# First head pair of a top-k attention and MoE kernel: k loaded through ScalarE's queue into its own PSUM banks, ones multiplied during the loads, first four tiles with 128 contraction rows

**Profile.** How to read it: one execution, slowest core, us unless ns; L and a number is a source line. 1 busy time by engine, 2 the same in 40 slices (tenths; PEclk the granted TensorE clock), 3 DMA queues, 4 the chain that set the end, 5 groups by cost and what they waited for, 6 DMA issues and landing times. The chain is left out here.

```text
span 450.5 us, 8693 instructions
## 1 busy us (share of the span) xinstructions
PE 396.5 (88%) x2769; PEld 341.6 (76%) x2769; DVE 286.2 (64%) x1399; ACT 238.4 (53%) x428; POOL 232.8 (52%) x225
## 2 busy tenths in 40 slices
PE   2986779989799799897788999999999999999993
PEld 1553547867587687686677888878899999999792
DVE  2599999999999999999899966501020202122210
ACT  2233468987887888888798883123112122131320
POOL 4045468889889789899899814302011101020310
PEclk9999977999999999999999999999999999999998
DMA  4213142033060240232100108968999776777400
GB/s 104 55 41 66 26 123 55 1 68 108 8 167 2 46 129 0 67 127 94 28 1 2 28 3 276 360 224 259 393 320 327 244 261 207 254 255 242 174 22 21
DMA packets 56354, 58.44 MB, mean 130 GB/s; under 512 B 37102, under 2 KB 37102, under 8 KB 56304
## 3 DMA queue, kind: packets, MB, share of 16 engines
q1 hardware_dynamic: 54128, 53.10, 38.1%
q0 software_dynamic: 2176, 4.73, 2.9%
HBM read 45.99 MB, written 13.92 MB: 133 GB/s over the span
## 5 line engine op out<-in xcount | busy, mean ns | idle before, releaser
L515 POOL TENSOR_TENSOR rest<-below,scores 128x576 f32<-128x576 f32 x69 | 96.2, 1411 | 45.0 <-DVE below L1239 45.0
L705 PE MATMUL ps_o<-v_aug,pT 128*128 128x128 f32 (+2 forms) x800 | 100.9, 275 | 0.7 <-ACT pT L1050 0.7
L705 PEld LDWEIGHTS ps_o<-v_aug,pT 128*128 128x128 f32 (+1 forms) x800 | 93.9, 181 | 2.2 <-issue 1.3
L520 POOL TENSOR_TENSOR probs<-scores,probs 128x576 f32<-128x576 f32 x66 | 93.0, 1426 | 1.0 <-ACT probs L1026 1.0
L1140 ACT ACTIVATE scores<-ps_s 128x288 f32<-128x288 f32 x64 | 26.1, 411 | 104.8 <-PE ps_s L943 102.0
L1174 DVE MAX8 cand<-scores 128x8 f32<-128x96 f32 x432 | 72.4, 241 | 12.1 <-ACT scores L1000 12.0
L676 PE MATMUL ps_t<-ident,probs 128*128 128x128 f32 x360 | 54.7, 284 | 21.1 <-ACT pT L1050 15.2
L676 PEld LDWEIGHTS ps_t<-ident,probs 128*128 128x128 f32 x360 | 39.4, 143 | 36.2 <-issue 19.9
L943 PE MATMUL ps_s<-scores 128*128 128x192 f32 (+3 forms) x448 | 66.5, 306 | 0.0
L943 PEld LDWEIGHTS ps_s<-scores 128*128 128x128 f32 x448 | 64.4, 191 | 1.0 <-issue 0.7
L584 POOL DMA_INDIRECT out_dram<-yo,numbers x15 | 13.8, 919 | 96.7 <-DVE yo L1515 77.8
(11 more groups left out here) (156 smaller groups left out, 399.4 us busy)
## 6 DMA issues: line engine op xcount, KB each, us to landing
w_sb<-in_moe_w_dram SPq DMA_DIRECT2D x9, 2048.0 KB
scores<-in_moe_w_dram SPq DMA_DIRECT2D x7, 2048.0 KB, 13.0
dispatched<-empty SPq DMA_DIRECT2D x18, 257.0 KB, 4.0
scores<-dispatched SPq DMA_DIRECT2D x21, 192.8 KB
out_dram<-empty SPq DMA_DIRECT2D x9, 256.0 KB, 2.6
q_nat<-in_q_dram SPq DMA_DIRECT2D x16, 128.0 KB, 2.4
k_nat<-in_k_dram SPq DMA_DIRECT2D x16, 128.0 KB, 2.4
v_aug<-in_v_dram SPq DMA_DIRECT2D x16, 128.0 KB, 2.4
```

What stands on the lines that cost most here:

```text
L515: nc.gpsimd.tensor_tensor(rest[:, n % 3, :], below[:, n % 3, :], score_tile(n), ALU.mult).then_inc(rest_ready, 1)
L520: nc.gpsimd.tensor_tensor(probs[:, n % PROBS, 0:S], score_tile(n), probs[:, n % PROBS, 0:S], ALU.subtract).then_inc(masked_ready, 1)
L705: last = nc.tensor.matmul(dst, lhs, v_aug[:, g % 2, c, h, 0:width], start=(c == 0), stop=(c == TT - 1))
```

**Timings so far.**

- time, median of 3 runs: 451.02 us (449.84 to 452.30)
- profiled execution, span: 450.5 us
- TensorE busy: 396.5 us (88%)
- VectorE busy: 286.2 us (64%)
- ScalarE busy: 238.4 us (53%)
- GpSimd busy: 232.8 us (52%)

**Task.**

```
scores = matmul(q, k.T) / sqrt(D)               # q, k, v: (2, 8, 576, 64) float32
kth    = the 32nd largest score of each row
attn   = softmax(scores where scores >= kth)
x      = matmul(attn, v), laid out as 1152 rows of 512
logits = x @ w_gate                             # 8 experts, top 1, capacity 288
h      = relu(rows of an expert @ w1[e])        # w1: (8, 512, 1024)
y      = h @ w2[e]                              # w2: (8, 1024, 512)
out    = gate probability * y, back at its row  # float32
```

**Change tried.** For the first pair alone, q is still loaded by SyncE's queue, and k by ScalarE's. TensorE does 44 matmuls of a 128x128 bf16 tile of ones into a score bank that nobody reads, then transposes q into ps_t and k into the second pair of score banks (XR), each when its own load is there. ScalarE copies 64 rows of q into lone_q, a stretch of a probs buffer whose other 64 rows VectorE has set to zero, and then all of q into qT; VectorE copies k into kT. The score matmuls of the first four tiles (head 0) take lone_q and all 128 rows of kT, where before they took 64 rows of both. The semaphores of the later pairs are renumbered.

```diff
--- before.py
+++ after.py
@@ -36,6 +36,7 @@
     LEAD = 22
     HELD = 30
     NEXT = 6
+    WAKE = 44
     CHOSEN = 18
     PAIRWISE = PAIRS - 2
     CHECKS = PAIRWISE + 3 * (PAIRS - PAIRWISE)
@@ -189,6 +190,7 @@
         o_slots = [ps_o[:, h, 0:TT * WIDE].rearrange("p (t d) -> p t d", t=TT) for h in range(2)]
 
         XR = ps_s[:, 1].rearrange("p h s -> p (h s)")
+        lone_q = probs[:, 0, 0:FULL * P]
         LOG = [ps_o[:, 0, SPARE + n % 2 * TT * E:SPARE + (n % 2 + 1) * TT * E].rearrange("p (t e) -> p t e", t=TT)
                for n in range(CH)]
         LOG += [ps_s[:, 0, 0, n * TT * E:(n + 1) * TT * E].rearrange("p (t e) -> p t e", t=TT) for n in range(VOTED - CH)]
@@ -212,6 +214,12 @@
         votes_kept = sem("votes_kept")
         votes_placed = sem("votes_placed")
         voted_ready = sem("voted_ready")
+        q_first_loaded = sem("q_first_loaded")
+        k_first_loaded = sem("k_first_loaded")
+        q_first_in_psum = sem("q_first_in_psum")
+        k_first_in_psum = sem("k_first_in_psum")
+        lone_clean = sem("lone_clean")
+        lone_ready = sem("lone_ready")
         qk_loaded = sem("qk_loaded")
         v_loaded = [sem("v_loaded0"), sem("v_loaded1")]
         qkT_in_psum = sem("qkT_in_psum")
@@ -342,8 +350,11 @@
                     sp.dma_start(dst[0:TAIL, FULL, h, 0:D], head[FULL * P:S, :]).then_inc(signal, 16)
 
             def load_qk(g):
-                if g > 0:
-                    sp.wait_ge(qkT_in_psum, 2 * g)
+                if g > 1:
+                    sp.wait_ge(qkT_in_psum, 2 * (g - 1))
+                else:
+                    sp.wait_ge(q_first_in_psum, 1)
+                    sp.wait_ge(k_first_in_psum, 1)
                 load_heads(g, q_h, q_nat, qk_loaded)
                 load_heads(g, k_h, k_nat, qk_loaded)
 
@@ -357,7 +368,7 @@
                 sp.wait_ge(bad_found, g + 1)
                 sp.dma_start(bad_row[0:1, :], bad[:, :]).then_inc(bad_gathered, 16)
 
-            load_qk(0)
+            load_heads(0, q_h, q_nat, q_first_loaded)
             sp.wait_ge(consts_ready, 6)
             load_v(0)
             load_v(1)
@@ -601,25 +612,40 @@
 
         @block.tensor
         def _(pe):
-            def transpose_nat(nat):
+            def transpose_nat(nat, turned, done):
 
                 for t in range(TT):
-                    last = nc.tensor.transpose(ps_t[:, t * P:(t + 1) * P], nat[:, t, :, :].rearrange("p h d -> p (h d)"),
+                    last = nc.tensor.transpose(turned[:, t * P:(t + 1) * P], nat[:, t, :, :].rearrange("p h d -> p (h d)"),
                                                ident[:, :])
-                last.then_inc(qkT_in_psum, 1)
+                last.then_inc(done, 1)
+
+            def wake(n):
+
+                pe.wait_ge(consts_ready, 2)
+                for _ in range(n):
+                    nc.tensor.matmul(ps_s[:, 0, 0, 0:P], ones[:, :], ones[:, :], start=True, stop=True)
+
+            def first_transposes():
+
+                pe.wait_ge(consts_ready, 4)
+                pe.wait_ge(psum_clean, 1)
+                pe.wait_ge(pads_zero, 2)
+                pe.wait_ge(q_first_loaded, LOADS // 2)
+                transpose_nat(q_nat, ps_t, q_first_in_psum)
+                pe.wait_ge(k_first_loaded, LOADS // 2)
+                transpose_nat(k_nat, XR, k_first_in_psum)
 
             def load_and_transpose(g, transposed):
                 if g == 3:
                     pe.wait_ge(votes_kept, 4)
 
-                pe.wait_ge(qk_loaded, LOADS * (g + 1))
+                pe.wait_ge(qk_loaded, LOADS * g)
                 if transposed > 0:
                     pe.wait_ge(pT_copied, transposed)
-                if g > 0:
-                    pe.wait_ge(nat_copied, 2 * g)
-                transpose_nat(q_nat)
+                pe.wait_ge(nat_copied, 2 * g)
+                transpose_nat(q_nat, ps_t, qkT_in_psum)
                 pe.wait_ge(nat_copied, 2 * g + 1)
-                transpose_nat(k_nat)
+                transpose_nat(k_nat, ps_t, qkT_in_psum)
 
             def qk_first(t):
 
@@ -630,6 +656,9 @@
                     for h in heads_of(t):
                         r = FULL if t == FULL else t - h * (FULL + 1)
                         dst = ps_s[h * TAIL:(h + 1) * TAIL, t % 2, half, 0:HALF] if t == FULL else ps_s[:, t % 2, half, 0:HALF]
+                        if t < FULL:
+                            last = nc.tensor.matmul(dst, lone_q[:, t * P:(t + 1) * P], kT[:, 0, keys], start=True, stop=True)
+                            continue
                         last = nc.tensor.matmul(dst, qT[h * D:(h + 1) * D, 0, r * P:min(S, (r + 1) * P)],
                                                 kT[h * D:(h + 1) * D, 0, keys], start=True, stop=True)
                 last.then_inc(s_in_psum, 1)
@@ -680,6 +709,7 @@
                 g, t = divmod(n, TILES)
                 pe.wait_ge(pT_copied, n + 1)
                 if n == 0:
+                    pe.wait_ge(psum_clean, 2)
                     pe.wait_ge(pads_zero, 6)
                 if t == 0:
 
@@ -773,15 +803,16 @@
                     nc.tensor.matmul(RANK, ones[:, :], r_hot[:, 0, t, :].unsqueeze(1).to_broadcast([P, TT + 1, E]),
                                      start=t == 0, stop=False)
 
-            pe.wait_ge(consts_ready, 4)
-            pe.wait_ge(psum_clean, 2)
-            pe.wait_ge(pads_zero, 2)
-            load_and_transpose(0, 0)
+            wake(WAKE)
+            first_transposes()
             naturals = 1
             for s in range(ALL + LEAD + 4):
                 if s < ALL:
                     if s < TILES:
                         if s == 0:
+                            pe.wait_ge(lone_clean, 1)
+                            pe.wait_ge(lone_ready, 2)
+                        if s == FULL:
                             pe.wait_ge(nat_copied, 2)
                         qk_first(s)
                     elif s % TILES == TILES - 1:
@@ -1005,8 +1036,8 @@
                 nc.scalar.activation(dst, ps_t[:, 0:S], ACT.Copy).then_inc(nat_copied, 1)
 
             def copy_pair(g):
-                copy_nat(2 * g + 1, qT[:, g % 2, :])
-                copy_nat(2 * g + 2, kT[:, g % 2, :])
+                copy_nat(2 * g - 1, qT[:, g % 2, :])
+                copy_nat(2 * g, kT[:, g % 2, :])
 
             def edges(i, g, tiles):
                 act.wait_ge(thr_checked, i + 1)
@@ -1078,7 +1109,14 @@
                 act.wait_ge(dif_ready, b + 1)
                 nc.scalar.activation(r_exp[:, :, :], r_dif[:, :, :], ACT.Exp).then_inc(rexp_ready, 1)
 
-            copy_pair(0)
+            for h in range(2):
+                head = k_h[h]
+                act.dma_start(k_nat[:, 0:FULL, h, 0:D],
+                              head[0:FULL * P, :].rearrange("(t p) d -> p t d", p=P)).then_inc(k_first_loaded, 16)
+                act.dma_start(k_nat[0:TAIL, FULL, h, 0:D], head[FULL * P:S, :]).then_inc(k_first_loaded, 16)
+            act.wait_ge(q_first_in_psum, 1)
+            nc.scalar.activation(lone_q[0:D, :], ps_t[0:D, 0:FULL * P], ACT.Copy).then_inc(lone_ready, 1)
+            nc.scalar.activation(qT[:, 0, :], ps_t[:, 0:S], ACT.Copy).then_inc(nat_copied, 2)
             for s in range(ALL + LEAD + 4):
                 p = s - LEAD
                 turned = TURNED.get(p - 5, -1)
@@ -1428,6 +1466,7 @@
 
             nc.vector.memset(q_nat[TAIL:P, FULL], 0.0).then_inc(pads_zero, 1)
             nc.vector.memset(k_nat[TAIL:P, FULL], 0.0).then_inc(pads_zero, 1)
+            nc.vector.memset(lone_q[D:P, :], 0.0).then_inc(lone_clean, 1)
             nc.vector.memset(ps_t[:, :], 0.0).then_inc(psum_clean, 1)
             nc.vector.memset(wg_heads[:, :, :, :], 0.0).then_inc(wg_clean, 1)
             nc.vector.memset(r_hot[:, :, TT, :], 0.0)
@@ -1436,6 +1475,8 @@
                 for e, width in enumerate(widths):
                     nc.vector.memset(limit[:, n, e:e + 1], float(E * width + E) + (BOOST / (e + 1) if e < 2 else 0.0)).then_inc(limits_ready, 1)
             dve.wait_ge(consts_ready, 4)
+            dve.wait_ge(k_first_in_psum, 1)
+            nc.vector.tensor_copy(kT[:, 0, :], XR[:, 0:S]).then_inc(lone_ready, 1)
             for m in range(GROUPS + 1):
                 if m < GROUPS:
                     found = candidates(m)
```

**After the run.** Run time went down by 1.4%.

The changed kernel takes 446.19 us (median of 4 runs, 444.26 to 446.51) against 451.66 us before (4 runs; the first three of them had the median of 451.02 us); the ratio on record is 0.9863 with a 95% interval of 0.9837 to 0.9889 (the two medians alone divide to 0.9879). In a second comparison, on another occasion, it was 446.60 against 451.24 us, 0.9893 (0.9860 to 0.9927). The profiled execution's span goes from 450.5 to 444.5 us.

A forecast was written before the change was run, and what follows sets the result against it. VectorE's top-k search was taken to bound the attention (busy 48.80 of 50 us). Four savings at its start, 1.5 + 1.5 + 1 + 1.6 = 5.6 us, led to a forecast of 445.5 us, range 443.2 to 449.2 us.

The forecast's parts named there:

- The transposes start 1.5 us earlier because the loads no longer run one behind the other: First loads: transposes waited for q and k until 7.25 us; two queues bring q at about 5.5 us, saving 1.5 us.
- the ones took back: First loads: the matmuls of ones lie in this wait and, ending late, take back some of the saving; no size given.
- q's copy no longer stands between the transposes, and two engines copy: 1.5 us: Start of the first pair: q's copy leaves the path between both transposes, copies run on different engines; about 1.5 us.
- The first tile comes 1 us earlier if TensorE is quick: First pair's score matmuls: ones and 128 rows bring 684 ns towards mid-attention's 403 ns; first tile about 1 us earlier.
- The gaps before the second and third tile go: 1.6 us: First tiles: they come faster than VectorE's 1.06 us search each, so its gaps before two tiles go; 1.6 us.
- The head start passes nearly whole to the end: Whole attention: VectorE's search bounds it, so an earlier start should pass through nearly whole to the end.
- Other engines may hold VectorE up later, in the way the time ends on the other side: Ones outlast loads, TensorE stays slow, other engines hold VectorE up later: about 450.5 us; no chance of its own given.

**Why the prediction was right, and what it did not see.**

The forecast was 445.5 us in a range of 443.2 to 449.2, and 446.19 us was measured against 451.66 before (ratio 0.9863). **The main cause of the gain is that VectorE, which limits the whole attention, gets to its steady search 5.72 us sooner (13.46 in place of 19.18 us). With the whole change in place but VectorE held back until 19.82 us, the kernel took 452.02 us, 0.9996 of before.**

The prediction added this lead up from four terms. Each is given in italics, with what the traces show for it:

- *The transposes start 1.5 us earlier because the loads no longer run one behind the other.* It was 1.38 us (5.87 in place of 7.25 us). The size was right, the reason only in part: the transposes of q no longer wait for k. What they follow now is the ones, without idle time between; with the ones left out they wait for q until 5.58 us, so that the ones took back up to 0.29 us, as the prediction had said they might (q's landing varies: in another trace it was at 5.85 us). Beside the ones the second queue has almost no share: with k back behind q on SyncE's queue, VectorE settled 0.25 us later, and the kernel took 446.20 us.
- *q's copy no longer stands between the transposes, and two engines copy: 1.5 us.* The time from the first transpose to the first score matmul was 4.11 us (7.25 to 11.36) and is 2.72 (5.87 to 8.59), 1.39 us less. Without the ones it is 3.39 us, so about half of this term is TensorE's quicker rate, which the prediction had counted in the third term alone.
- *The first tile comes 1 us earlier if TensorE is quick.* From the first score matmul to the first search 3.08 became 1.92 us, 1.16 us less. The score matmuls take 406 ns with the ones; they took 684 ns before the change, and 687 ns at the median with the ones left out.
- *The gaps before the second and third tile go: 1.6 us.* VectorE's lead grows from 3.93 us at the first search to 5.72 us behind the third, 1.79 us.

The measured terms sum to 5.72 us, where 5.6 were forecast. With the ones left out VectorE is 2.66 us ahead (16.52 in place of 19.18 us): the ones give the other 3.06. Two more statements of the prediction concern what becomes of the lead:

- *The head start passes nearly whole to the end.* This was right for the total only. Of the 5.72 us, 4.59 reach the end of the attention (276.85 in place of 281.44 us). VectorE waited 1.44 us longer for its readbacks of 128 flags (4.68 in place of 3.24 us), and the rest of the attention took 0.31 us less. Behind the attention another 1.4 us is gained in the profiled pair (from the end of the attention to the end of the span 169.1 and 167.7 us): before, TensorE waited 0.98 us for the second expert's w2 and 0.96 for a copy where it now waits 0.47. Seven further traces, of the variants and of the changed kernel again, have 167.5 to 168.9 us for this stretch, so part of that is scatter; no run isolates it. That the time still came out near the forecast is thus partly luck: 1.13 us lost in the attention were made up behind it, by something that the prediction did not have.
- *Other engines may hold VectorE up later, in the way the time ends on the other side.* It was not another engine but a DMA of 512 bytes. The prediction had no term for it, though the trace of before had four such waits.

The readbacks also take most of what the ones give. The ones bring 3.06 us at the start, but without them the kernel took 446.64 us (0.9880 of before, against 0.9863 and 0.9893 for the changed kernel in two comparisons): no difference clear of noise. In one trace each the readbacks cost 2.97 us without the ones, 4.68 and 5.71 with them, so that they give back 1.7 to 2.7 us of the lead; the rest of the attention was 0.5 to 0.9 us shorter without the ones, which is within the 1.2 us by which it differs from trace to trace. The time is therefore not in proportion to the start: 3.06 us less of a lead cost nothing that could be measured, and 6.36 us less (the search held back) cost 5.4 to 5.8 us. When the 44 matmuls of 128 columns became 11 of 512, VectorE settled at 12.93 us, the readbacks cost 2.40 us, and the kernel took 443.89 us against 446.60 on the same chip. With idle instructions in place of the ones it took 447.24 us.

TensorE's clock is not what took the head start. From 20 to 60 us the profile prints a mean granted clock of 0.63 after the change and of 1.00 before it, but the kernel before ran the same score matmuls at 684 ns up to 46 us, which is what they take in the changed kernel where its granted clock is 0.50, and at 403 ns only from 53 us on. Both kernels were slow for most of that stretch. With start and waits subtracted, the attention of the changed kernel lasted 258.7 us, that of the kernel before 259.0 us.

What is shown is that late readbacks and loads of instruction queues fall together: 38 of 38 late ones have such a load beside them, and all 54 readbacks without one were on time. Which readbacks are late goes with TensorE's stream at the start and not with VectorE's: the second, fourth, fifth and ninth are late in all five traces that have the 44 matmuls, also in the one in which VectorE's search was held back by 6.36 us, and in none of the four others are all of these late. Why such a load holds a readback up, why 16 others with a load beside them were on time, and whether VectorE's own instructions come late and only look like a late landing, stays open. Two forecasts of the late ones from the length of the stream were wrong in part (with 11 wide matmuls and with 88 idle instructions), so no rule for it is shown.

The Trainium skill, in "Runtime: NRT & Kernel Launch", section "Instruction fetch mechanics", says that a sequencer refills its instruction memory in blocks of 16 KiB through a DMA queue of its own, and that the cost is "mostly hidden". The size agrees here for one queue: q8 made 25 loads of 0.41 MB in sum, 16.4 KB each; the loads on q14 are of 8 KB. Whether the cost is hidden the runs do not settle: VectorE waited 2.4 to 6.6 us in a run for readbacks that had such loads beside them, but no run takes the loads away.

**What to carry to other kernels.**

Where one engine is full for most of the run, time its first steady work to the microsecond: most of a microsecond gained there can reach the end (here 4.59 of 5.72 us at the end of the attention), and keeping TensorE busy during the loads, separate PSUM banks and copies on two engines are worth only what they bring to that engine. Count the small DMA round trips that this engine waits for as well: their landing varied from 1.9 to 3.8 us, which is more than any one of the four terms was worth. Hold a granted clock of 1.00 early in a run against the duration of a matmul of a known shape before believing it. Judge a part of a few microseconds by the engine's own milestones in the trace, since the total can hide it.

**What the runs showed of the hardware.**

- In the kernel before, TensorE's score matmuls with 64 rows kept to 684 ns up to 46 us, although the engine was busy for 5.00 of 5 us from 15 to 20 and again from 20 to 25 us. With 128 rows and no ones they took 687 ns up to 13.9 us and 406 ns from 14.7 us on, and the spacing of the score copies fell from 1.92 to 1.68 and then 0.97 us by the fourth tile. With the ones, 64 rows ran at 402 ns from the first tile to 20 us. So the quick rate came with the ones, and about 8 us later with the 128 rows alone (k's transposes were quick at 6.86 us with the ones); no run has the new order with neither.
- In the changed kernel from 25 us on the granted clock and the durations go together: the same matmul (64 rows, 288 columns) took 684 ns where the granted clock of the changed kernel was 0.50 (25 to 30 and 40 to 45 us), the lower of its two levels (1.2 GHz), and 402 ns where it was 1.00 (from 65 us), the higher (2.4 GHz). The two durations differ by a factor of 1.7, not 2. The Trainium skill, "TensorE: Matmul & The Clock Gate", Part 1, has a clock gate that gives 1.2 GHz at rest and 2.4 GHz once the engine has been busy. The trace agrees with two such levels, by the 684 and 402 ns.
- The granted clock in the windows does not show the first slow stretch: before the change it reads 1.00 up to 60 us, also where the matmuls took 684 ns.
- After its early quick stretch the changed kernel fell back to 681 to 684 ns at 24 us. From 25 us on its granted clock was 0.50 to 0.75 in stretches of 5 us, and it came back to 1.00 at 65 us. The kernel before was at the quick rate from 53 us, and its granted clock was 0.73 from 60 to 65 us and 0.50 from 65 to 70 us. Ahead of both falls TensorE had waited for ScalarE's copies (2.1 us from 20 to 25 us, and 1.3 us from 55 to 65 us before the change). VectorE was busy for 39.62 of the 40 us from 20 to 60 us all the same.
- A 512-byte load landed in 1.9 to 2.0 us when no load of instructions fell beside it (54 of 54), and in 2.3 to 3.8 us in 38 of the 54 cases with one.
